# More buffers for bias stores and relu tiles, and a shifted share of work in the last two supertiles of a position bias

**Trace summary.** One profiled execution on the slowest core, in us unless ns is written; L12 is line 12 of the kernel. 1 busy time (PEld: TensorE's weight loads), 2 busy tenths in 40 slices (PEclk: granted clock), 3 DMA queues, 4 the chain that ended last, 5 costly groups with the idle time before them and its releaser, 6 DMA issues.

```text
span 1029.9 us, 20383 instructions
## 1 busy us (share of the span) xinstructions
PE 996.9 (97%) x7608; PEld 867.2 (84%) x7608; DVE 502.8 (49%) x1173; ACT 493.3 (48%) x1024; POOL 294.9 (29%) x506
## 2 busy tenths in 40 slices
PE   6779999999999999999999999999999999999998
PEld 3457777776777999999999999998989989899897
DVE  8757676676683232313131317854454444544543
ACT  7778787787893321212121325543343443433433
POOL 1039888888874710000000235700000000000000
PEclk9989999999999999999999999999999999999999
DMA  5883533525312410000000112300000000000000
GB/s 138 229 246 72 139 72 84 146 52 155 96 31 60 140 41 1 1 0 0 0 0 0 41 62 82 103 1 31 1 31 0 0 31 0 31 0 0 32 1 31
DMA packets 96042, 56.10 MB, mean 54 GB/s; under 512 B 64224, under 2 KB 81632, under 8 KB 95968
## 3 DMA queue, kind: packets, MB, share of 16 engines
q1 hardware_dynamic: 95872, 55.11, 19.1%
q10 hardware_dynamic: 96, 0.00, 0.0%
HBM read 39.46 MB, written 15.63 MB: 53 GB/s over the span
## 4 chain that ended last, share of the span: by engine, by line
PE 73%; DVE 1%; issue 0%; POOL 0%; ACT 0%; ACTq 0%; DVEq 0%
PE ps L1049 42%; PE ps L1108 20%; PE ps L1076 7%; PE ps L1001 2%; PE ps L949 1%; PE ps L962 1%; DVE s_sb L769 0%; POOL probs L503 0%; PE ps L976 0%; PE ps L925 0%; DVE p_t L783 0%; DVE row_min L769 0%; DVE x_lo L824 0%; ACT o_sb L729 0%; DVE xT L790 0%
## 5 line engine op out<-in xcount | busy, mean ns | idle before, releaser
L1049 PE MATMUL ps<-x_hi,w_all 128*128 128x384 f32 x1632 | 437.8, 336 | 1.2 <-ACT ta L675 1.2
L1049 PEld LDWEIGHTS ps<-x_hi,w_all 128*128 128x128 f32 x1632 | 296.8, 188 | 7.2 <-DVE xT L790 1.7
L1049 PE MATMUL ps<-x_lo,w_all 128*128 128x384 f32 x816 | 273.2, 335 | 0.0
L1108 PE MATMUL ps<-w_all,g_hi 128*128 128x512 f32 x576 | 179.7, 393 | 0.0
L1049 PEld LDWEIGHTS ps<-x_lo,w_all 128*128 128x128 f32 x816 | 153.2, 188 | 3.9
L523 POOL TENSOR_TENSOR w_all<-raw,w_all 128x256 fp32r<-128x256 f32 x100 | 77.5, 806 | 272.9 <-ACT w_all L649 272.8
L769 DVE CUSTOM_DVE_ANT_0 s_sb<-ps,bias_h 128x576 f32<-128x576 f32 (+1 forms) x160 | 114.8, 753 | 78.3 <-PE ps L949 62.2
L503 POOL TENSOR_SCALAR probs<-probs,row_inv 128x576 f32<-128x576 f32 (+1 forms) x160 | 120.9, 766 | 8.5 <-DVE row_inv L799 8.5
L584 ACT ACTIVATE probs<-s_sb,row_min 128x576 f32<-128x576 f32 (+1 forms) x160 | 122.2, 770 | 0.9 <-DVE row_min L769 0.8
L1108 PEld LDWEIGHTS ps<-w_all,g_hi 128*128 128x128 f32 x576 | 106.3, 188 | 19.2 <-issue 1.2
L1108 PE MATMUL ps<-w_all,g_lo 128*128 128x512 f32 x288 | 113.9, 395 | 0.0
(11 more groups left out here) (78 smaller groups left out, 1326.6 us busy)
## 6 DMA issues: line engine op xcount, KB each, us to landing
bias_scratch<-p_t SPq DMA_DIRECT2D x36, 296.0 KB, 3.9
raw<-in_moe_w_out SPq DMA_DIRECT2D x22, 256.0 KB, 3.1
bias_h<-bias_scratch SPq DMA_DIRECT2D x16, 288.0 KB, 4.3
raw<-in_moe_w SPq DMA_DIRECT2D x18, 256.0 KB, 3.0
out<-o_sb SPq DMA_DIRECT2D x18, 256.0 KB, 2.1
q_in<-in_q SPq DMA_DIRECT2D x32, 128.0 KB, 2.4
bias_h<-bias_scratch SPq DMA_DIRECT2D x16, 256.0 KB, 3.5
v_in<-in_v SPq DMA_DIRECT2D x32, 128.0 KB, 2.4
```

Source lines behind the costliest of these rows:

```text
L1049: last = pe.matmul(ps[:, bank, 0:BLK], w[:, at:at + P], x[:, kt, :], start=(kt == 0 and n == 0), stop=(kt == KT - 1 and n == 2))
L1108: last = pe.matmul(ps[:, O_BANK + t, :], g[:, ft % 4, t * P:(t + 1) * P], w[:, wout_d(ft):wout_d(ft) + DM], start=(opens and i == 0), stop ...
```

**Old kernel.**

- time, median of 3 runs: 1032.11 us (1031.05 to 1032.77)
- the profiled execution's own time: 1032.09 us
- its span: 1029.9 us
- busy share of the span, PE / DVE / ACT / POOL: 97% / 49% / 48% / 29%
- bias stage: from about 5 us to 65 us of the span
- DMA share in 15:25, 25:35, 35:45, 45:55, 55:65 us: 0.80, 0.96, 0.73, 0.83, 0.73
- granted TensorE clock in the same stretches: 1.00, 1.00, 0.84, 0.99, 0.86
- DVE busy us in the same stretches, of 10: 8.92, 9.08, 6.14, 9.33, 4.42
- ACT busy us in the same stretches, of 10: 9.76, 7.78, 7.25, 8.80, 7.09

**Task.**

```python
def _attn_ref(q, k, v, w1, b1, w2):
    B, H, S, D = q.shape                    # 4, 8, 576, 64
    scores = (1.0 / np.sqrt(D)) * np.matmul(q, k.transpose(0, 1, 3, 2))
    pos = np.arange(S)
    psi_rel = np.log1p(np.abs((pos[:, None] - pos[None, :]).astype(np.float32)))
    psi_i = np.log1p(np.maximum(pos[:, None].astype(np.float32), 1.0))
    x = (psi_rel / psi_i)[..., None]
    h = np.maximum(x @ w1 + b1, 0.0)        # 32 hidden
    bias = h @ w2                           # 8 heads
    scores = scores + bias.transpose(2, 0, 1)[None, :, :, :]
    attn = np.exp(scores - np.max(scores, axis=-1, keepdims=True))
    attn = attn / (np.sum(attn, axis=-1, keepdims=True) + 1e-09)
    return np.matmul(attn, v)

# x = attention output as (B*S, H*D) = (2304, 512)
# h = max(x @ w1, x @ w2, x @ w3); x = h @ w_out          (d_ff 768)
# h = x @ w_in; g = h if h >= 1, 0 if h <= -1, else (h + 1)**2 / 4
# return g @ w_out                                        (d_ff 2048)
```

**Modification.** The store buffers `bias_o` become eight and the sets of relu tiles four; the fourth set lies behind the eight buffers in `p_t`. In supertiles 34 and 35 VectorE makes the fourth relu tile too, and the copy of supertile 34 out of PSUM goes from ScalarE to VectorE. ScalarE gets one more instruction at the start, an exponent of one column directly behind the two logarithms. `nconst` gets a second column for the copies of supertiles 34 and 35. The waits are counted anew to fit.

```diff
--- before.py
+++ after.py
@@ -83,9 +83,11 @@
         xT = sb("xT", [P, KT, TOK])
         xT_flat = xT[:, :, :].rearrange("p k n -> p (k n)")
 
-        HIDS = 3
-        assert KT * TOK >= HIDS * G4 * LTW
-        hid = [xT_flat[:, e * G4 * LTW:(e + 1) * G4 * LTW].rearrange("p (g c) -> p g c", g=G4) for e in range(HIDS)]
+        HIDS = 4
+        NB = 8
+        LAST = NSUP - 2
+        assert KT * TOK >= (HIDS - 1) * G4 * LTW
+        hid = [xT_flat[:, e * G4 * LTW:(e + 1) * G4 * LTW].rearrange("p (g c) -> p g c", g=G4) for e in range(HIDS - 1)]
         ident = sb("ident", [P, P])
         raw = sb("raw", [P, 2, UNIT])
 
@@ -96,7 +98,7 @@
             w1c = sb("w1c", [P, 1], c=att)
             b1c = sb("b1c", [P, 1], c=att)
             nb1 = sb("nb1", [P, 1], c=att)
-            nconst = sb("nconst", [P, 1], c=att)
+            nconst = sb("nconst", [P, 2], c=att)
             row_sc = sb("row_sc", [P, S // G4], c=att)
 
             v_in = sb("v_in", [P, 2, 2, NT, D], c=att)
@@ -104,7 +106,9 @@
             s_sb = sb("s_sb", [P, 4, S], c=att)
             probs = sb("probs", [P, RING, 2 * S], c=att)
             p_t = sb("p_t", [P, 2, 2, T, S], c=att)
-            bias_o = p_t[:, :, :, :, :].rearrange("p i e c j -> p (i e c j)")[:, 0:4 * BW].rearrange("p (e y) -> p e y", e=4)
+            p_t_flat = p_t[:, :, :, :, :].rearrange("p i e c j -> p (i e c j)")
+            bias_o = p_t_flat[:, 0:NB * BW].rearrange("p (e y) -> p e y", e=NB)
+            hid.append(p_t_flat[:, NB * BW:NB * BW + G4 * LTW].rearrange("p (g c) -> p g c", g=G4))
             tqk = sb("tqk", [P, 2, 3, NT * P], c=att)
             row_min = sb("row_min", [P, RING, 2], c=att)
             row_sum = sb("row_sum", [P, RING, 2], c=att)
@@ -150,8 +154,8 @@
         hid_ok = sem("hid_ok")
         hid_act = sem("hid_act")
         bias_ps = sem("bias_ps")
-        bias_sb = sem("bias_sb")
-        bias_free = [sem(f"bias_free{e}") for e in range(4)]
+        bias_sb, bias_dve = sem("bias_sb"), sem("bias_dve")
+        bias_free = [sem(f"bias_free{e}") for e in range(NB)]
         bias_in = [[sem(f"bias_in{e}_{t}") for t in range(NT)] for e in range(2)]
         qk_in = [sem(f"qk_in{e}") for e in range(2)]
         vv_in = [sem(f"vv_in{e}") for e in range(2)]
@@ -233,6 +237,14 @@
                 par, at = 1 - par, stage_at(w + NT)[1]
             return par, slice(at, at + P)
 
+        def stored(n, e):
+
+            return 16 * ((n - 1 - e) // NB + 2)
+
+        def hid_count(s):
+
+            return 3 * (s + 1) + max(0, s + 1 - LAST)
+
         def y_count(u):
 
             return T * (u // NT) + min(u % NT, T)
@@ -291,7 +303,7 @@
         @block.sync
         def _(sp):
 
-            for e in range(4):
+            for e in range(NB):
                 sp.sem_inc(bias_free[e], 16)
             for r in range(G4):
                 lanes = slice(r * HID, (r + 1) * HID)
@@ -357,15 +369,18 @@
             load_qk(0)
 
             def store_bias(s):
-                sp.wait_ge(bias_sb, s + 1)
+                if s == LAST:
+                    sp.wait_ge(bias_dve, 1)
+                else:
+                    sp.wait_ge(bias_sb, min(s + 1, NSUP - 1))
                 skew = bias_f[s * SUP * H * RS:(s + 1) * SUP * H * RS + SUP].rearrange("(i x) -> i x", i=SUP)
                 sp.dma_start(skew[:, 0:H * RS].rearrange("i (h r) -> i h r", h=H)[:, :, 0:BW],
-                             bias_o[:, s % 4, :]).then_inc(bias_free[s % 4], 16)
-
-            def first_bias(h, t, stored):
-
-                for e in range(4):
-                    sp.wait_ge(bias_free[e], 16 * ((stored - 1 - e) // 4 + 2))
+                             bias_o[:, s % NB, :]).then_inc(bias_free[s % NB], 16)
+
+            def first_bias(h, t, n):
+
+                for e in range(NB):
+                    sp.wait_ge(bias_free[e], stored(n, e))
                 load_bias(0, h, t)
 
             for s in range(NSUP):
@@ -541,6 +556,7 @@
             act.activation(row_sc[:, :], row_sc[:, :], ACT.Ln, bias=1.0).then_inc(a_act, 1)
             act.wait_ge(iota_ok, G4 + 2)
             act.activation(log_t[:, :], log_t[:, :], ACT.Ln, bias=1.0).then_inc(a_act, 1)
+            act.activation(row_den[:, 0, 0:1], quad[:, :], ACT.Exp)
             act.wait_ge(a_dve, 5)
             act.wait_ge(a_act, 2)
 
@@ -553,18 +569,20 @@
 
             def bias_copy(s):
 
-                e = s % 4
+                e = s % NB
                 at = pair_at(ring(s))
+                col = int(s >= LAST)
                 act.wait_ge(bias_ps, s + 1)
-                act.wait_ge(bias_free[e], 16 * (s // 4 + 1))
+                act.wait_ge(bias_free[e], 16 * (s // NB + 1))
                 act.activation(bias_o[:, e, :].rearrange("p (c y) -> p c y", c=2), ps[:, at:at + 2, 0:HB],
-                               ACT.Identity, scale=1.0 / SCALE, bias=nconst[:, 0:1]).then_inc(bias_sb, 1)
+                               ACT.Identity, scale=1.0 / SCALE, bias=nconst[:, col:col + 1]).then_inc(bias_sb, 1)
 
             hidden_act(0)
             hidden_act(1)
             act.wait_ge(const_ps, 1)
-            act.activation(nconst[0:96, :], ps[0:96, 0, 0:1], ACT.Copy, scale=1.0 / SCALE).then_inc(const_sb, 1)
-            act.wait_ge(const_sb, 1)
+            act.activation(nconst[0:96, 0:1], ps[0:96, 0, 0:1], ACT.Copy, scale=1.0 / SCALE).then_inc(const_sb, 1)
+            act.activation(nconst[:, 1:2], ps[:, 0, 0:1], ACT.Copy, scale=1.0 / SCALE).then_inc(const_sb, 1)
+            act.wait_ge(const_sb, 2)
             def first_turn():
 
                 act.wait_ge(turn_ps, 1)
@@ -589,8 +607,8 @@
                 i, t = u // NT, u % NT
                 act.wait_ge(px_ps, u + 1)
                 if u == 0:
-                    for e in range(4):
-                        act.wait_ge(bias_free[e], 16 * (NSUP // 4 + 1))
+                    for e in range(NB):
+                        act.wait_ge(bias_free[e], stored(NSUP, e))
                 if t == 0 and i >= 2:
                     act.wait_ge(o_ps, 2 * (i - 2) + 2)
                 act.activation(p_t[:, i % 2, :, :, t * P:t * P + HALF].rearrange("p h c j -> p (h c) j"),
@@ -648,12 +666,12 @@
                     act.wait_ge(c_item, NF1 * (NBLK - 1) + (u - U1 - FREE) // 2 + 1)
                 act.activation(w_hi[:, at:at + UNIT], raw[:, u % 2, :], ACT.Copy).then_inc(w_hi_ok, 1)
 
-            for s in range(2, NSUP):
+            for s in range(2, LAST):
                 hidden_act(s)
                 bias_copy(s - 2)
                 if s == TURN + 1:
                     first_turn()
-            for s in range(NSUP - 2, NSUP):
+            for s in (LAST - 2, LAST - 1, NSUP - 1):
                 bias_copy(s)
             for w in SLOTS:
                 slot(w)
@@ -735,7 +753,7 @@
         def _(dve):
 
             dve.memset(row_sum[:, :, :], 1.0).then_inc(a_dve, 1)
-            dve.memset(nconst[96:P, :], 0.0).then_inc(a_dve, 1)
+            dve.memset(nconst[96:P, 0:1], 0.0).then_inc(a_dve, 1)
             dve.wait_ge(iota_ok, G4 + 1)
             dve.tensor_scalar(row_sc[:, :], row_sc[:, :], quad[:, 0:1], 1.0, ALU.add,
                               ALU.max).then_inc(a_rows, 1)
@@ -757,6 +775,15 @@
                 at = pair_at(TURN + 1)
                 dve.tensor_tensor(qk_lo[:, 0, :, MAIN:S], ps[:, at, 0:P].rearrange("p (a j) -> p a j", a=2),
                                   qk_hi[:, 0, :, MAIN:S].bitcast(F32), ALU.subtract).then_inc(lo_ok, NT)
+
+            def bias_copy(s):
+
+                e = s % NB
+                at = pair_at(ring(s))
+                dve.wait_ge(bias_ps, s + 1)
+                dve.wait_ge(bias_free[e], 16 * (s // NB + 1))
+                dve.tensor_scalar(bias_o[:, e, :].rearrange("p (c y) -> p c y", c=2), ps[:, at:at + 2, 0:HB],
+                                  1.0 / SCALE, nconst[:, 1:2], ALU.mult, ALU.add).then_inc(bias_dve, 1)
 
             def add_bias(u, h):
                 i, t = u // NT, u % NT
@@ -776,8 +803,8 @@
                 i, t = u // NT, u % NT
                 dve.wait_ge(py_ps, y_count(u) + 1)
                 if u == 0:
-                    for e in range(4):
-                        dve.wait_ge(bias_free[e], 16 * (NSUP // 4 + 1))
+                    for e in range(NB):
+                        dve.wait_ge(bias_free[e], stored(NSUP, e))
                 if t == 0 and i >= 2:
                     dve.wait_ge(o_ps, 2 * (i - 2) + 2)
                 dve.tensor_copy(p_t[:, i % 2, :, :, t * P + HALF:(t + 1) * P].rearrange("p h c j -> p (h c) j"),
@@ -833,7 +860,7 @@
                                   w_hi[:, at:at + UNIT].bitcast(F32), ALU.subtract).then_inc(w_ok, 1)
 
             for s in range(NSUP):
-                for g in range(3):
+                for g in range(3 if s < LAST else G4):
                     if s >= HIDS and g == 0:
                         dve.wait_ge(bias_ps, s - HIDS + 1)
                     dve.tensor_scalar(hid[s % HIDS][:, g, 0:reach(s)], log_t[:, 0:reach(s)],
```

(10 more changed lines are left out.)

**Outcome.** Change in run time: -0.34%.

| | before | after |
|---|---|---|
| time, median of 6 runs each | 1031.59 us (1029.97 to 1032.78) | 1028.08 us (1027.00 to 1028.65) |
| span of the profiled execution | 1029.9 us | 1026.5 us |
| last bias store issued, us of the span | 66.44 | 62.72 |
| first scores of attention | 64.74 | 55.21 |

The ratio of the times is 0.9966, with a 95% interval of 0.9955 to 0.9976: faster by 0.34%, or 3.5 us. The spans differ by 3.4 us, so the two traces show the whole of it.

What follows compares the result with a forecast made beforehand. The prediction took VectorE's relu work, freed of waits, to bound the bias stage: first scores 7.4 us earlier, less 2 us for DMA, an expected gain of 5.5 us, giving 1026.6 us, range 1023.6 to 1030.2 us.

Steps and rivals of the forecast that it cites:

- The stage ends sooner, and the kernel by as much as attention's later tiles: Bias stage: what follows starts when it is through, so microseconds saved there shorten the kernel by about as many.
- VectorE's relu work is the longest chain once the waits are gone; it ends near 55.0 us, and the first scores start near 57.3 us, 7.4 us earlier: Bias stage: relu end at 59.49 us less 5.5 us of waits, plus two tiles of some 0.5 us each.
- the sum: End of VectorE's relu work: 59.49 us less 5.5 us of waits is 54.0; two added tiles make it 55.0.
- The 2.3 us: End of the bias stage: time from the last relu tile's end (62.48 us) to the first scores (64.74 us).
- DMA takes back 2 us of that: Second and third attention tiles: bias loads behind up to eight stores wait longer, taking 2 us off the 7.4 us.
- the forecast gain of 5.5 us: Whole kernel: first scores 7.4 us earlier, less 2 us for DMA, expected as a gain of 5.5 us.
- Eight buffers take ScalarE's waits away: Bias stage: eight buffers cover gaps while the queue issues q and k loads; ScalarE waited 8.2 us for buffers.
- The fourth set of relu tiles uncouples the engines: Bias stage: a fourth set uncouples the engines; VectorE waited 5.5 us for a free set.
- The early exponent gains nothing, and the copy on VectorE costs little: Moving the 1.28 us table load gains nothing; VectorE's copy, some 0.75 us, runs beside TensorE's last supertile and scores.

**Why the forecast of a shorter time held, and which of its steps did not.**

Main cause: with four buffers for the bias stores, the buffers ran out whenever the SyncE queue, which issues the stage's stores and loads in order, was behind. The whole stage stood still, and the queue was then fed less than it could take: between 10 and 80 us it waited 14.0 us for ScalarE's copies, and 11.6 us with the change. With eight buffers alone, nothing else changed, the kernel took 1027.84 us against 1031.62 us, the full gain (3.8 us, beside 3.5 us of the whole change). By 65 us of the span the DMA engines had moved more: in the stretches of 10 us from 15 to 65 us they ran at 219, 273, 207, 232 and 211 GB/s before and at 229, 275, 263, 196 and 297 after, which sums to 1.18 MB more. At the 300 GB/s of a busy stretch that is, as an estimate, 3.9 us of transfers, and the last bias store was issued 3.7 us earlier (62.72 against 66.44 us).

- **The stage ends sooner, and the kernel by as much as attention's later tiles.** Right if the stage is taken to end with its last bias store, 3.7 us earlier: the lead is 3.6 us at the third attention tile (a tile is 128 rows) and 3.4 us at the end of the span. The compute of the stage ended far earlier still, and that did not make the kernel shorter by as much.
- **VectorE's relu work is the longest chain once the waits are gone; it ends near 55.0 us, and the first scores start near 57.3 us, 7.4 us earlier.** Right for the compute alone, and too careful: the relu work ended at 54.00 us, 1.0 us before the sum, and the scores started at 55.21, 9.5 us earlier, since only 1.2 us and not 2.3 lay between them. The 2.3 us had been read from a stretch in which TensorE ran at the lower clock: it had idled 2.1 us, the granted clock was 0.50 (1.2 GHz) from about 62.5 to 65 us, and the last 24 matmuls of the stage took 2.23 us, against 1.23 us at a granted clock of 1.00 in the kernel after. So 1.0 us of the lead is clock. But this chain did not set the time, because attention needs the bias back from DRAM.
- **DMA takes back 2 us of that.** The mis-sized term: of 9.5 us at the first scores 6.1 us were lost by the end. Waits for the bias took 5.5 us of the lead: VectorE idled 6.15 us before the second attention tile and 0.86 us before its second head, against 1.29 and 0.18 us before the change. Another 0.7 us is TensorE's clock (below). The two errors, 2.1 us too little gain in compute and 4.1 us too little loss, ran against each other, so that the forecast gain of 5.5 us was 2 us too large and not 4; that much of its nearness is luck. The DMA shares before already warned of it: in the five stretches of 10 us from 15 to 65 us they were 0.80, 0.96, 0.73, 0.83 and 0.73, which is 40.5 us of work, and a stage 9.5 us shorter leaves 40.5 us for it, without a gap. The bias stores and loads had to be through whatever the compute did.
- **Eight buffers take ScalarE's waits away.** Only in part: 8.2 us fell to 3.7 us, in one piece at the last copy, where all eight were waiting to be stored or on their way.
- **The fourth set of relu tiles uncouples the engines.** Wrong as a part of the gain. With four sets and four buffers the kernel took 1031.63 us against 1031.62 us: VectorE waited 3.7 us for tiles instead of 5.5, and 8.9 us instead of 6.9 for the first scores; and with eight buffers and three sets it had no wait for tiles left.
- **The early exponent gains nothing, and the copy on VectorE costs little.** Right: with eight buffers and four sets but ScalarE's work left in place and no early exponent, the time was 1028.30 us, beside 1028.08 us of the whole change. With eight buffers alone the first scores even started 0.3 us sooner (54.89 against 55.21 us) than with the whole change, where VectorE makes two more relu tiles. The table load took 1.28 us at either place, and at the start it moved ScalarE's first relu tile from 5.49 to 5.77 us. The Trainium skill, in *ScalarE: Activation LUTs*, section *What ACT_TABLE_LOAD costs*, gives about 1283 ns for the load, which the trace confirms.

The lead is not to be had by putting one load elsewhere. With the second tile's bias loaded 13 supertiles (groups of 16 rows) sooner its wait for bias went, but ScalarE then waited 4.59 us for a buffer at the last copy and the third tile 3.17 us for its own bias; the second tile started at 64.05 us in both traces. With nine loads of q and k moved from the stage to behind the fourth tile's bias, the second tile started 4.3 us sooner and the fifth waited 2.69 us; the time, 1027.24 us, can't be told apart from that of the change.

A smaller part of the loss is TensorE's clock. In the kernel after it idled 6.4 us before the third tile's scores, and the granted clock was 0.50, that is 1.2 GHz, from about 62 to 75 us. In the kernel before it was 0.50 from about 62.5 to 65 us, 1.00 from 66 to 72 us, and 0.50 again from about 72.5 to 79 us. So the third tile's scores fell at the lower clock only in the kernel after: they took 1.80 us (66.50 to 68.30) instead of 1.06 (70.86 to 71.92), and 0.7 us of the lead went there.

**What to carry to other kernels.**

When producers wait for store buffers, more buffers are worth the idle time of the transfer path that they fill, not the waits that they take away: sum the bytes moved per stretch, and ask when the last transfer could land if the path never paused. Where the consumer reads back what was stored, look at when the last stored piece returns and what else stands in the same in-order queue; the lead of the compute counts only up to there. And of a change with several parts, run each alone: here one of four, the eight buffers, carried all that could be measured.

**What the runs showed of the hardware that was not expected.**

A load of 128 bytes takes 0.40 to 0.46 us of the issuing queue (1.84 us for four, 2.02 us for five), hardly less than loads of 16 KB (0.52 us at least), and more than the shortest issue of a 288 KB bias load in the kernel after:

```profile
65.31 0.32 SPq L364 DMA_DIRECT2D bias_h<-bias_scratch  x1
```

So the bytes of a transfer do not tell what its issue takes. Nine loads of 128 bytes stood there between the bias stores, in the places of nine real loads of q and k, which needed 0.88 us of the queue each. Most of their 3.9 us fell into time in which the queue had nothing ready to issue: between 42 and 59 us it waited 7.4 us for copies when nothing stood in those places, and 3.4 us with the small loads there. The last store still came 1.45 us later, one quarter of what the nine real loads cost it. The Trainium skill says, in *DMA: Bandwidth & Descriptors*, section *Issuing engines are not separate DMA queues*, that issuing from several engines saves only the time of the issuing sequencer, which is usually small beside the transfer. No run here issues these loads from a second engine; for loads of 128 bytes the issues were not small, as the 1.45 us show.

More engine work did not raise the DMA rate in every stretch. Between 45 and 55 us, where the queue was issuing loads of q and k, the DMA share was 0.72 with ScalarE and VectorE ahead, and with those loads out of the way it was 0.93.
